# Moving the rounding step of a dense activation from VectorE to ScalarE, and checking the bounds of table words

## What was changed

The rounding splits in two: ScalarE adds the constant with a second activation behind `turns`, and VectorE subtracts the constant and then `turns` in one instruction, which gives the fraction with its sign turned; the sine's scale is negated for that. The wait for the reductions that dump into `whole` moves from VectorE to ScalarE. Apart from that the helper that reads the table words drops its argument to skip the bounds check, so that each word read is checked against 0 and the largest tile count.

```diff
@@ turn_of @@
                 table[0:1, 4 * r + T_START:4 * r + T_WHOLE + 1] if isinstance(r, int) else table[0:1, bass.ds(4 * r + T_START, 3)],
-                engines=[engine], min_val=0, max_val=MAXT,
-                skip_runtime_bounds_check_because="sums of tile counts made on the chip, which add up to MAXT at most")
+                engines=[engine], min_val=0, max_val=MAXT)
@@ ScalarE, dense @@
                     act.activation(turns[:, :], hidden_bank(c, f)[:, :], ACT.Copy, scale=INV_2PI, bias=0.25).then_inc(turns_made, 1)
+                    at_least(act, frac_made, n)
+                    if c > 0:
+                        at_least(act, early_logits, CT * NE * (c - 1) + min(max(3 * (f - 1), 0), CT * NE))
+                    act.wait_ge(turns_made, n + 1)
+                    act.activation(whole[:, :], turns[:, :], ACT.Copy, bias=ROUND).then_inc(whole_made, 1)
...
                     act.wait_ge(frac_made, n + 1)
-                    act.activation(cosine[:, :], frac[:, :], ACT.Sin, scale=TWO_PI).then_inc(cos_made, 1)
+                    act.activation(cosine[:, :], frac[:, :], ACT.Sin, scale=-TWO_PI).then_inc(cos_made, 1)
@@ VectorE, dense @@
-                    dve.wait_ge(turns_made, n + 1)
-                    if c > 0:
-                        at_least(dve, early_logits, CT * NE * (c - 1) + min(max(3 * (f - 1), 0), CT * NE))
-                    dve.tensor_scalar(whole[:, :], turns[:, :], ROUND, ROUND, ALU.add, ALU.subtract).then_inc(whole_made, 1)
                     dve.wait_ge(whole_made, n + 1)
-                    dve.tensor_tensor(frac[:, :], turns[:, :], whole[:, :], ALU.subtract).then_inc(frac_made, 1)
+                    dve.scalar_tensor_tensor(out=frac[:, :], in0=whole[:, :], scalar=ROUND, in1=turns[:, :],
+                                             op0=ALU.subtract, op1=ALU.subtract).then_inc(frac_made, 1)
```

## The computation

```python
# attention: q, k, v (4, 8, 768, 64); mask: key < 4 (sink) or 0 <= pos - key < 128
a = softmax(where(keep, q @ k.T / 8, -1e9)); attn_out = a @ v
x = attn_out, heads joined           # (3072, 512)
h = x @ w_in                         # w_in (512, 2048)
x = (h * np.cos(h)) @ w_out          # w_out (2048, 512)
logits = x @ w_gate + modality_bias[modality_id]     # 8 experts
e_idx = np.argmax(logits, axis=1); gate_w = softmax(logits)[e_idx]
for e in range(8):                   # w1[e] (512, 1024), w2[e] (1024, 512)
    mask = e_idx == e
    out[mask] = gate_w[mask, None] * (np.maximum(x[mask] @ w1[e], 0.0) @ w2[e])
```

## Where the time went without the edit

| | |
|---|---|
| time, median of 3 (lowest to highest) | 1058.18 us (1057.99 to 1058.22) |
| span of the profiled execution | 1056.6 us |
| TensorE (PE) busy | 1045.6 us, 99% |
| VectorE (DVE) busy | 680.2 us, 64% |
| ScalarE (ACT) busy | 468.8 us, 44% |
| rounding, VectorE L1392, 96 times | 41.1 us, 428 ns each |
| turns, ScalarE L997, 95 times | 56.6 us, 596 ns each |
| sine, ScalarE L1005, 96 times | 60.7 us, 632 ns each |
| TensorE's share of the chain that ended last | 93% |

### Its profile

How to read it: one execution, slowest core, us unless ns; L and a number is a source line. 1 busy time by engine, 2 the same in 40 slices (tenths; PEclk the granted TensorE clock), 3 DMA queues, 4 the chain that set the end, 5 groups by cost and what they waited for, 6 DMA issues and landing times.

```text
span 1056.6 us, 18441 instructions
## 1 busy us (share of the span) xinstructions
PE 1045.6 (99%) x5854; PEld 900.3 (85%) x5855; DVE 680.2 (64%) x1507; ACT 468.8 (44%) x975; POOL 284.3 (27%) x374
## 2 busy tenths in 40 slices
PE   8999999999999999999999999999999999999997
PEld 8999999888888888888888887888988998899996
DVE  7899999866687568748757867976852222622223
ACT  6888888755433343333334335335442222521222
POOL 6888888501000000000000000431332232322222
PEclk9999999999999999999999999999999999999999
DMA  6677788525220010002002000002372101311100
GB/s 198 203 217 213 203 252 261 184 82 161 80 80 1 1 60 21 1 0 80 1 1 81 1 1 37 7 23 81 122 261 79 56 31 54 109 54 60 39 20 21
DMA packets 57358, 90.71 MB, mean 86 GB/s; under 512 B 11470, under 2 KB 40526, under 8 KB 57168
## 3 DMA queue, kind: packets, MB, share of 16 engines
q1 hardware_dynamic: 50816, 75.17, 22.5%
q0 software_dynamic: 6208, 14.40, 4.2%
q10 hardware_dynamic: 272, 0.39, 0.2%
HBM read 70.86 MB, written 21.69 MB: 88 GB/s over the span
## 4 chain that ended last, share of the span: by engine, by line
PE 93%; POOL 3%; DMA 1%; issue 1%; DVE 1%; ACT 0%; POOLq 0%; SPq 0%; DVEq 0%; ACTq 0%
PE twin L1869 25%; PE bank L1919 13%; PE twin L1919 13%; PE twin L1991 12%; PE twin L2006 12%; PE bank L1791 6%; PE bank L1770 2%; PE twin L1758 2%; PE twin L1757 2%; PE bank L1798 2%; POOL k_lo L660 1%; PE bank L1957 1%; POOL qs L662 1%; PE bank L1808 1%; DMA raw_k<-k_twice 1%
## 5 line engine op out<-in xcount | busy, mean ns | idle before, releaser
L731 POOL DMA_INDIRECT list_scratch<-entry,slot_i x24 | 26.9, 1121 | 471.6 <-DVE slot_i L1491 460.4
L1869 PE MATMUL twin<-x_hi,w_hi 128*128 128x512 f32 x380 | 151.1, 398 | 0.0
L1869 PE MATMUL twin<-x_hi,w_lo 128*128 128x512 f32 x380 | 150.4, 396 | 0.0
L1869 PE MATMUL twin<-x_lo,w_hi 128*128 128x512 f32 x380 | 150.3, 396 | 0.0
L1991 PE MATMUL twin<-xg_both,w_hi 128*128 128x256 f32 x768 | 140.2, 282 | 0.3 <-DVE xg_both L1517 0.2
L1617 DVE SCALAR_TENSOR_TENSOR g_lo<-twin,g_hi 128x256 fp32r<-128x256 f32 x96 | 40.8, 425 | 142.2 <-ACT g_hi L1041 142.0
L1991 PEld LDWEIGHTS twin<-xg_both,w_hi 128*128 128x128 f32 x768 | 121.8, 188 | 7.1 <-issue 1.0
L1005 ACT ACTIVATE turns<-turns 128x512 f32<-128x512 f32 x96 | 60.7, 632 | 132.0 <-DVE turns L1394 132.0
L1376 DVE CUSTOM_DVE_ANT_0 whole<-y_sb,raw 128x512 f32<-128x512 f32 x160 | 109.8, 686 | 1.9
L997 ACT ACTIVATE turns<-twin 128x512 f32<-128x512 f32 x95 | 56.6, 596 | 117.1 <-PE twin L1869 117.0
L1991 PE MATMUL twin<-xg_both,w_lo 128*128 128x256 f32 x384 | 107.2, 279 | 0.0
(11 more groups left out here) (247 smaller groups left out, 2420.7 us busy)
## 6 DMA issues: line engine op xcount, KB each, us to landing
raw<-w_expert SPq DMA_DIRECT2D x24, 512.0 KB, 5.4
raw_q<-q_twice SPq DMA_DIRECT2D x31, 384.0 KB, 3.8
raw<-w_dense SPq DMA_DIRECT2D x16, 512.0 KB, 4.6
raw_k<-k_twice SPq DMA_DIRECT2D x16, 448.0 KB, 3.9
raw_k<-k_twice SPq DMA_DIRECT2D x16, 416.0 KB, 4.7
v_sb<-v_n SPq DMA_DIRECT2D x16, 384.0 KB, 4.2
xT_scratch<-x_stage SPq DMA_DIRECT2D x16, 384.0 KB, 3.8
x_raw<-xT_scratch SPq DMA_DIRECT2D x6, 1024.0 KB, 5.4
```

The costliest lines, as they stand in the source:

```text
L1869: last = pe.matmul(hidden_bank(c, f)[:, :], a[:, w], b[:, k, :], start=k == 0 and x == 0, stop=k == KD - 1 and x == 2)
```

## Expected

The prediction took TensorE to bound the kernel where the change acts. It summed 1058.2 us, 0.5 for the last dense block and 0 to 0.3 for checks to 1058.8 us, range 1057.6 to 1060.8.

## Timing with the edit

About level: a run takes 0.32% more time than it did.

The changed kernel takes 1061.41 us (median of 7, 1061.14 to 1061.77), the kernel before on the same chip 1058.04 us: 3.37 us more, a ratio of 1.0032 with a 95% interval of 1.0022 to 1.0041. The profiled execution spans 1059.8 us, 3.2 us more than the one before.

A forecast was written before the change was run, and what follows sets the result against it.

The forecast's parts named there:

- Control work is hidden behind queued products: Between expert turns: no TensorE gap in 23.36 us from tile to tile, so three checked words a turn most likely stay hidden.
- The price of a check: At the expert turn loads: no row priced a bounds check; the sum allowed 0 to 0.3 us for all checks.
- the rival: Checks outlast TensorE's queue: nine turn loads, three words each, 2.7 us, giving 1061.4 us; slower by over 0.2% had chance 0.15.
- 41 us leave VectorE and nothing comes of it: Dense stage: 41 us of work leave VectorE without gain, a block needing about 4.3 us plus hops, below TensorE's 5.6.
- The last block adds 0.5 us: Last dense block: addition, then 1.05 us weight split on ScalarE start the cosine about 0.5 us later, adding about 0.5 us.

## Afterwards

### Why the prediction was wrong

The forecast was 1058.8 us with a range to 1060.8, most likely no change; measured were 1061.41 us, 3.4 us (0.32%) over the kernel before.

The main cause is the bounds checks. With the checks alone in the kernel before it took 1059.96 us, 1.83 more; and in the changed kernel TensorE falls 2.6 us behind at the three places where the table words are loaded (0.71 + 1.17 + 0.73), of 3.37 in all.

**"Control work is hidden behind queued products": this step failed.** It was read from two tile starts 23.36 us apart, at 843.08 and 866.44 us, which showed no gap. These are tiles inside one turn, and no words are loaded between them: the trace before has the loads at 770 to 774, 898 to 901 and 1037 to 1041 us only. I had not looked where the line of the load runs. At these three places the checks are not hidden. In the kernel before with nothing but the checks put in, they cost:

- First load, 0.73 us counted from the transposes ahead of it: TensorE waits for VectorE, whose three checks take 0.86 us in the changed kernel and which had 0.2 us to spare before.
- Second load, 0.85 us: TensorE has run out of queued products, and its weight load stands 1.23 us (1.21 in the changed kernel) for nothing but its own instructions, for 0.32 before. Queued products hide TensorE's own control work only while there are some.
- Third load, 0.46 us: TensorE waits for ScalarE, whose three checks take 0.68 us and which had 0.22 us to spare before.

Making VectorE check twice, 0.41 us more of its time, added 0.4 and 0.5 us at the first two loads; making ScalarE check twice, 0.37 us more, added 0.65 at the third, of which 0.3 is a gap elsewhere that I can't explain. So the length of the checks is paid where that engine comes last, less what it had to spare.

**The price of a check** was missing from the rows, and the rival took an assumed 0.1 us for each of 27 words. Nine words an engine are checked, in three turns, at 0.23 (ScalarE) to 0.28 us (VectorE, TensorE) with the gaps between; a turn costs 0.5 to 1.2 us. That the rival's sum (1061.4 us) met the measured time is chance: a third of the loads, each at three times the price.

**"41 us leave VectorE and nothing comes of it": right.** TensorE is busy 100.00 of 100 us in the middle of the dense stage after as before. With the addition on ScalarE in 93 of 96 blocks the dense stage took no longer than before (-0.12 us).

**"The last block adds 0.5 us": right in kind, but the term was too small and the reason given for it was not the one.** The dense stage costs 0.8 us in three blocks: TensorE waits 0.3 us more in the first, and its weight load 0.4 us more in the last (0.67 for 0.25), which by itself is near the 0.5. What I left out is the table that ScalarE loads before the first sine behind exponentials. The load was hidden while VectorE rounded, as in the last block but one of the kernel before:

```profile
729.27 1.28 ACT L1005 ACT_TABLE_LOAD   x1
729.28 0.43 DVE L1392 TENSOR_SCALAR whole<-turns 128x512 f32<-128x512 f32 x1 [0.43 <-ACT turns L997]
```

Now the addition goes first and the load comes behind it. In the first block of the changed kernel (chain that ended last: start us, us, what):

```profile
205.70 0.61 ACT turns L996
...
206.33 0.63 ACT whole L1001
...
206.98 1.28 ACT L1003
208.27 0.20 ACT sine L1003
208.48 0.53 ACT turns L1009
```

The 1.28 us are the load; VectorE had the fraction ready at 207.75 (its step ran from 207.06 for 0.69 us), the sine of the block began at 208.38, and TensorE waited 0.3 us. The Trainium skill ("ScalarE: Activation LUTs", section "What ACT_TABLE_LOAD costs") gives about 1283 ns for the load itself; the trace agrees with 1.28 us. In the last two blocks (timeline of the changed kernel):

```profile
730.68 1.28 ACT L1009 ACT_TABLE_LOAD   x1
...
731.98 0.63 ACT L1009 ACTIVATE turns<-turns 128x512 f32<-128x512 f32 x1
...
734.37 0.60 ACT L996 ACTIVATE turns<-twin 128x512 f32<-128x512 f32 x1 [0.31 <-PE twin L1870]
...
735.08 0.63 ACT L1001 ACTIVATE whole<-turns 128x512 f32<-128x512 f32 x1
...
735.62 1.04 ACT L980 ACTIVATE w_hi<-raw 128x1024 fp32r<-128x1024 f32 x1
735.78 0.19 DVE L1492 TENSOR_REDUCE slot_i<-weighed 128x4 int32<-128x32 f32 x1
735.89 0.68 DVE L1394 SCALAR_TENSOR_TENSOR turns<-whole,turns 128x512 f32<-128x512 f32 x1
736.60 0.63 ACT L1009 ACTIVATE turns<-turns 128x512 f32<-128x512 f32 x1
...
739.46 0.19 PEld L1920 LDWEIGHTS twin<-w_hi,g_hi 128*128 128x128 f32 x1 [0.67 <-DVE g_lo L1407]
```

The sine of the block before the last began at 731.98 where it had been 730.56. From `turns` of the last block to its sine it is 2.23 us, and was 1.81; TensorE's weight load waits 0.67 for 0.25. The weight split (735.62 to 736.66), which I named, ends just as the fraction does at 736.57, so it is not what holds the sine by itself; the addition and VectorE's late start at 735.89, behind its routing work (`slot_i`), do. With the addition taken off ScalarE in the first and last block the time did not fall (1061.37 us); with the last block but one as well it fell to 1060.44. The sine's table is loaded once more in the middle of the dense stage; there the sine begins at 646.03 us for 645.64 before, of which the first block makes 0.3, and TensorE does not wait.

**A part of the cost at the loads comes with the dense change after all**, and no step of the prediction had it: at these places TensorE loses 1.8 us in the old program with the checks and 2.6 in the changed one. Of the 0.8 between them,

- 0.3 is at the third load, where the gap behind a branch of ScalarE is 0.41 us in the changed kernel and 0.11 with the checks alone. With 96 activations that never run put into ScalarE's program the gap went to 0.39 us and the cost of the third load from 0.46 to 0.72, so the place of the code is enough to make it.
- 0.3 is at the second, where the gap behind a branch of VectorE is 0.46 us in the changed kernel and 0.14 with the checks alone, and TensorE waits 0.29 us for VectorE's low part. This is read from the traces; no run moved VectorE's code alone.
- 0.2 is ahead of the first and is not the checks': the gather there fell 0.2 us earlier in the one trace. Counted from the transposes behind it, the first load costs 0.69 us in the changed kernel and 0.73 with the checks alone.

### What to carry to other kernels

Before saying that control work is hidden, find in the trace where its line runs and what TensorE does just there; a tile boundary without a gap says nothing of one with a load. In a handover between engines the instructions of the engine that comes last are paid in full, less what it had to spare (here 0.68 to 0.86 us of checks, less 0.2), so a check belongs where its engine has work queued. And before work is moved onto ScalarE, look for blocks in which a table load was hidden by another engine's step (here the first and the last but one of the dense stage).

### What the runs showed of the hardware

- A checked word is a register step of 147 (ScalarE), 148 (TensorE) or 183 ns (VectorE) and an assertion of 18 or 23 ns, with gaps between of mostly 30 to 40 ns, on TensorE 60; a second check of the same word has a register step of 40 to 50 ns.
- The load of three words took 0.70 to 0.78 us, shortest on ScalarE and longest on TensorE.
- The gap behind one and the same branch of ScalarE was 0.11 us, and 0.39 with nothing changed but code ahead of it that never runs (0.41 in the changed kernel); and a branch over 96 activations and their waits that never run was followed by 3.28 us in which ScalarE did nothing, near the start of the kernel. The Trainium skill ("Runtime: NRT & Kernel Launch", section "Instruction fetch mechanics") says that a taken branch to instructions outside the small window already fetched makes the engine stall for a fetch; the idle time and two more packets on an instruction queue (34 for 32) agree with it, while no run shows the fetch itself.
- One execution was 0.9 us late in the attention, though its kernel (the addition off ScalarE in the first and last block) was changed only behind it and its median does not show it (1062.20 us against 1061.37). So steps of a trace are to be taken between two places and not from its start.
